# Attention with sinks and two MLPs on one core: a 192-key window per half block in 64x64 score tiles, and a reordered first MLP tile

## The chip, the cores and the metric
One core of a Trainium2 chip. The metric is the device time of one execution in microseconds (us); lower is better. TensorE (PE) does the matmuls, VectorE (DVE), ScalarE (ACT) and GpSimd (POOL) the rest, SyncE (SP) issues the transfers.

## What is computed
```
q, k, v: (2, 8, 768, 64); n_sink = 4; window = 128
scores = q @ k.T / 8
keep   = (key < 4) or (0 <= query - key < 128)
a      = exp(scores - max) / (sum + 1e-9)          # over the kept keys
x      = (a @ v) as (1536, 512)                    # tokens x (heads * 64)
h      = x @ w_in_1                                # 2048 wide
g      = (a0 + a1 h + a2 h^2 + a3 h^3) / (1 + |b0||h| + |b1| h^2 + 1e-6)
x      = g @ w_out_1                               # 512 wide
out    = (relu(x @ w_in_2))^2 @ w_out_2            # (1536, 512), fp32
```

## The kernel before
**Attention.** The 12 blocks (2 batches of 6) hold 128 queries each. The 8 heads of a block are 4 pairs, so there are 48 pairs; a step `s` of each engine's loop does two of them, and later stages lag: step s scores pairs s and s+1, turns (transposes) s-4 and s-3, weighs (values) s-6 and s-5. `SLOTS` is 55, so steps 48 to 54 only drain. `scores` (L402) takes one fp32 matmul per head, 64 rows of the array by 128 queries, the two heads of a pair in the two halves of the rows; its 264 columns are the keys of the previous and of the own block, each followed by the 4 sink keys, which `k_f` carries for every block. `mask_scores` (L795, VectorE) adds the mask, writes the row to `p_sb` and its maximum to `nmax`; `exp_pair` (L625, ScalarE) does the exponential; `turn_p` (L434) transposes 128 columns at a time; `copy_turned` (L636, ScalarE) copies to `pt_sb`; `weigh_values` (L444) multiplies by the values in 128x64 tiles, one per half of the queries; a column of ones in `v_sb` gives the sum. In the 8 blocks with two blocks before them (`FAR`), the sink columns of all heads are packed apart (`p_cat`: L677, L872), transposed once (`turn_sinks`, L471), copied (L863) and weighed by two matmuls (`weigh_sinks`, L480) against a block-diagonal table `vs_sb` built at the start (L343 to L358, L691, L884). The first block of a batch has only its own 128 keys. `normalise` (L780) divides into `xn`, `turn_x` (L493) transposes it, L686 and L878 split it into `x_hi` and `x_lo`; `X_SLOTS` puts block i at step 4(i+2)+2.

**The MLPs.** 48 tiles each (3 chunks of 512 tokens by 16 of 128 hidden). `up` (L501) is 12 matmuls of 512 columns, `down1_tile` (L534) and `down2_tile` (L555) 12 each, every one a product of the hi and lo parts in fp32r. Between up and down, ScalarE runs `head`, `invert` and `cast_g`, VectorE `make_q`, `make_p`, `finish_g` and `split_g`. The first four up tiles are woven into steps 48, 50, 52 and 54; `down1_tile(0)` uses four banks, the fourth of which also holds transposed x, and waits there for the last `x_lo`. After that, down and up tiles alternate.

**Order.** All order is written by hand: each engine runs its queue as it stands and waits on counting semaphores. SP's queue loads keys and queries of block i, values of block i-1, then two weight tiles of the ring `raw` (L292 to L298). GpSimd builds the masks and the sink table, then splits weight tiles into hi and lo (L368). `wo` lies partly over attention's buffers; the first `FREE` = 5 tiles of it don't, so tile `FREE` waits for the last `x_lo`.

Of the kernel before, what the change touches and what calls it, by code (L numbers as in the profile page):

```python
# [20 lines left out]
def sink_attention_two_mlps(nc: bass.Bass, n_sink, q_f, k_f, v_t, v_sink, w_in_1, w_out_1,  # L21
# [14 lines left out]
    D = v_t.shape[2] // HEADS  # L36
    VD = D + 2
    NS = n_sink
    SEG = BLK + NS
# [11 lines left out]
    KB = 4  # L51
    SLOTS = PAIRS_ALL + 7
    QB = 3
    PB = 2
    PTB = 4
    SR = HEADS * NS
# [3 lines left out]
    with ctx:  # L60
# [19 lines left out]
        k_sb = sb("k_sb", [128, KB, PAIRS, SEG], scope=att)  # L80
        q_sb = sb("q_sb", [128, QB, PAIRS, BLK], scope=att)
        v_sb = sb("v_sb", [128, KB, HEADS, VD], scope=att)

        vs_raw = sb("vs_raw", [3 * SR, BATCH, VD], scope=att)
        own_head = sb("own_head", [3 * SR, HEADS], scope=att)
        vs_f = sb("vs_f", [3 * SR, BATCH, HEADS, VD], scope=att)
        vs_sb = sb("vs_sb", [3 * SR, BATCH, HEADS, VD], f32r, scope=att)
        ident = sb("ident", [128, 128], scope=att)
        mask = sb("mask", [128, 6, 2, SEG], bf16, scope=att)
        p_sb = sb("p_sb", [128, PB, HEADS, 2, SEG], scope=att)  # L90
        pt_sb = sb("pt_sb", [128, PTB, 2, 2, BLK], scope=att)
        p_cat = sb("p_cat", [128, 3, SR], f32r, scope=att)
        pst_sb = sb("pst_sb", [3 * SR, BLK], f32r, scope=att)
# [11 lines left out]
        FREE = 5  # L105
# [19 lines left out]
        k_in = [sem(f"k_in{i}") for i in range(KB)]  # L125
        v_in = [sem(f"v_in{i}") for i in range(KB)]
        first_in = [sem(f"first_in{j}") for j in range(4)]
        vs_cast, vs_split = sem("vs_cast"), sem("vs_split")
        vs_in = sem("vs_in")
# [5 lines left out]
        vs_ready = sem("vs_ready")  # L135
# [10 lines left out]
        ps_cast = sem("ps_cast")  # L146
        ps_ready = sem("ps_ready")
        ps_turned = sem("ps_turned")
        pst_ready = sem("pst_ready")
        o_done = sem("o_done")  # L150
# [56 lines left out]
        def window(i):  # L207

            c = i % KB
            if i % NT == 0:  # L210
                return slice(c, c + 1), (c,), 0
            if c:
                return slice(c - 1, c + 1), (c - 1, c), 1
            return slice(0, KB, KB - 1), (0, KB - 1), 0


        MASK_KIND = {}
        for i in range(NB):
            MASK_KIND.setdefault((min(i % NT, 2), window(i)[2]), len(MASK_KIND))

        CONSTS = 3 + sum(2 + (t == 1) + (t > 0) for t, _ in MASK_KIND)
        VS_STEPS = 2 + 3 * 2 + BATCH


        FAR = [i for i in range(NB) if i % NT >= 2]


# [762 lines left out]
```

## Time and profile before

| | |
|---|---|
| runs | 626.66 us median of 3 (625.12 to 632.25) |
| the profiled execution | 629.69 us, span 628.0 us |
| PE / DVE / ACT / POOL busy | 98% / 62% / 51% / 22% of the span |
| chain that ended last | PE 94%, of it the MLP matmuls (L530, L548, L570) 83% |
| granted TensorE clock, mean | 0.995 of 2.4 GHz |
| DMA | 30.12 MB, mean 48 GB/s |

The share of an engine is time in which an instruction of it was under way. Matmuls overlap, so a mean duration is longer than what one adds; the chain of waits gives what a stage adds. PEld is the loading of weights, which runs beside the matmuls.

### The profile page before, as it was taken

Reading aid. Unit: us, or ns where it says so; the run is one execution under the profiler, and the core shown is the slowest. Engines: PE = TensorE matmul, PEld = TensorE weight load, DVE = VectorE, ACT = ScalarE, POOL = GpSimd, SP = SyncE. Lnnn points to the kernel's source line nnn. Section 1 sums busy time; section 2 is a strip of 40 time slices with the busy share of each in tenths; the row PEclk is TensorE's granted clock in tenths of the full one; section 3 lists DMA queues with packets and bytes.
Section 4 is the critical chain, followed back from the end, with each engine's and each line's share of the span. In section 5 each row is a group of like instructions: output and inputs, shape, how many; then the busy total and the mean of one; then the engine's idle time right before and its main releaser. Section 6 shows DMA issues by size and latency. Waiting matters only on the chain.

```text
span 628.0 us, 9175 instructions
## 1 busy us (share of the span) xinstructions
PE 615.2 (98%) x3471; PEld 505.8 (81%) x3471; DVE 388.9 (62%) x747; ACT 319.4 (51%) x578; POOL 137.6 (22%) x148
## 2 busy tenths in 40 slices
PE   8899997999999999999999999999999999999997
PEld 6688886888888888888888888888888888888886
DVE  4778756999987999879998854444332222322222
ACT  5788874788666777657777532222222112222221
POOL 5735511332000000000002478885100000000000
PEclk9999999899999999999999999999999999999999
DMA  7846520211000000000000133331010000010001
GB/s 204 247 145 205 151 88 1 67 51 52 18 1 0 1 1 2 0 1 0 1 1 18 51 87 98 98 91 30 1 67 2 1 0 1 25 43 0 1 0 68
DMA packets 27742, 30.12 MB, mean 48 GB/s; under 512 B 14641, under 2 KB 15153, under 8 KB 27697
## 3 DMA queue, kind: packets, MB, share of 16 engines
q1 hardware_dynamic: 27696, 29.52, 15.5%
q8 instruction: 28, 0.46, 0.3%
q14 instruction: 18, 0.14, 0.1%
HBM read 26.36 MB, written 3.15 MB: 47 GB/s over the span
## 4 chain that ended last, share of the span: by engine, by line
PE 94%; DVE 2%; ACT 1%; SPq 1%; DMA 1%; issue 1%; ACTq 0%
PE ps L530 41%; PE ps L548 21%; PE ps L570 21%; PE ps L467 3%; PE ps L416 3%; PE ps L441 3%; DMA k_sb<-in_k_f_dram 1%; PE ps L497 1%; PE ps L489 1%; SPq L287 0%; ACT x_hi L686 0%; SPq L283 0%; ACT p_sb L634 0%; DVE vs_sb L884 0%; DVE qs L822 0%
## 5 line engine op out<-in xcount | busy, mean ns | idle before, releaser
L530 PE MATMUL ps<-x_hi,wi_hi 128*128 128x512 f32 x384 | 150.1, 391 | 0.0
L530 PE MATMUL ps<-x_hi,wi_lo 128*128 128x512 f32 x384 | 150.1, 391 | 0.0
L530 PE MATMUL ps<-x_lo,wi_hi 128*128 128x512 f32 x384 | 149.4, 389 | 0.0
L921 DVE TENSOR_TENSOR g_lo<-pv,g_hi 128x512 fp32r<-128x512 f32 x48 | 35.5, 740 | 171.8 <-ACT g_hi L749 171.8
L749 ACT ACTIVATE g_hi<-pv 128x512 fp32r<-128x512 f32 x48 | 30.4, 633 | 198.3 <-PE ps L570 190.4
L548 PE MATMUL ps<-g_hi,wo 128*128 128x512 f32 x384 | 127.7, 394 | 3.2 <-DVE g_lo L896 3.2
L570 PE MATMUL ps<-wo,g_hi 128*128 128x512 f32 x384 | 126.0, 390 | 0.0
L548 PEld LDWEIGHTS ps<-g_hi,wo 128*128 128x128 f32 x384 | 72.8, 190 | 18.6 <-issue 3.4
L530 PEld LDWEIGHTS ps<-x_lo,wi_hi 128*128 128x128 f32 x384 | 72.5, 189 | 15.3
L530 PEld LDWEIGHTS ps<-x_hi,wi_hi 128*128 128x128 f32 x384 | 72.2, 188 | 15.1
L530 PEld LDWEIGHTS ps<-x_hi,wi_lo 128*128 128x128 f32 x384 | 72.1, 188 | 15.0
L570 PEld LDWEIGHTS ps<-wo,g_hi 128*128 128x128 f32 x384 | 72.1, 188 | 15.0
L548 PE MATMUL ps<-g_lo,wo 128*128 128x512 f32 x192 | 75.4, 393 | 0.0
L570 PE MATMUL ps<-wo,g_lo 128*128 128x512 f32 x192 | 74.7, 389 | 0.0
L383 POOL TENSOR_SCALAR wi_hi<-raw 128x512 fp32r<-128x512 f32 x32 | 19.9, 621 | 223.2 <-PE ps L548 195.9
L707 ACT ACTIVATE g_hi<-pv 128x512 fp32r<-128x512 f32 x48 | 30.4, 633 | 48.6 <-DVE pv L847 28.1
L385 POOL TENSOR_TENSOR wo<-raw,wo 128x512 fp32r<-128x512 f32 x32 | 43.8, 1370 | 33.5 <-DVE g_lo L896 31.6
L385 POOL TENSOR_TENSOR wi_lo<-raw,wi_hi 128x512 fp32r<-128x512 f32 x32 | 47.8, 1495 | 2.7
L917 DVE TENSOR_TENSOR pv<-qs 128x512 f32<-128x512 f32 x48 | 48.3, 1006 | 0.0
L548 PEld LDWEIGHTS ps<-g_lo,wo 128*128 128x128 f32 x192 | 36.5, 190 | 7.9
L570 PEld LDWEIGHTS ps<-wo,g_lo 128*128 128x128 f32 x192 | 36.2, 189 | 7.7
L812 DVE CUSTOM_DVE_ANT_0 p_sb<-ps,mask 128x264 f32<-128x264 f32 (+1 forms) x96 | 34.0, 404 | 13.6 <-PE ps L416 9.7
(68 smaller groups left out, 781.0 us busy)
## 6 DMA issues: line engine op xcount, KB each, us to landing
raw<-in_w_in_dram SPq DMA_DIRECT2D x32, 256.0 KB, 2.8
raw<-in_w_out_dram SPq DMA_DIRECT2D x32, 256.0 KB, 2.7
v_sb<-in_v_t_dram SPq DMA_DIRECT2D x12, 256.0 KB, 3.3
out_dram<-raw SPq DMA_DIRECT2D x12, 256.0 KB, 2.3
k_sb<-in_k_f_dram SPq DMA_DIRECT2D x11, 264.0 KB, 4.4
q_sb<-in_q_f_dram SPq DMA_DIRECT2D x11, 256.0 KB, 4.5
k_sb<-in_k_f_dram SPq DMA_DIRECT2D x2, 132.0 KB, 2.4
q_sb<-in_q_f_dram SPq DMA_DIRECT2D x2, 128.0 KB, 2.4
```

The costliest lines, as they stand in the source:

```text
L383: nc.gpsimd.tensor_scalar(hi, raw[:, n % RAWS, :], 1.0, 0.0, ALU.mult, ALU.add).then_inc(w_hi, 1)
L385: nc.gpsimd.tensor_tensor(lo, raw[:, n % RAWS, :], fl(hi), ALU.subtract).then_inc(w_lo, 1)
L416: last = nc.tensor.matmul(ps[:, s_bank(2 * p + a), 0:len(slots) * cols].rearrange("p (j k) -> p j k", k=cols), q_sb[rows, i % QB, g, :], k ...
L441: last = nc.tensor.transpose(ps[:, bank, c:c + BLK], p_sb[:, i % PB, 2 * g + a, j, 0:BLK], ident[:])
L530: last = nc.tensor.matmul(ps[:, bank, :], wt[:, f, w], xt[:, d, t], start=(k == 0), stop=(k == 3 * KT - 1))
L548: last = nc.tensor.matmul(ps[:, j, :], wt[:, w], gt[:, n % 2, :], start=(f == 0 and k == 0), stop=(f == FT - 1 and k == 2))
L570: last = nc.tensor.matmul(ps[:, j, :], gt[:, n % 2, g], wt, start=(f == 0 and k == 0), stop=(f == FT - 1 and k == 2))
L707: nc.scalar.activation(g_hi[:, n % 2, :], pv[:, n % 2, :], ACT.Copy).then_inc(ghi_done, 1)
L749: nc.scalar.activation(g_hi[:, n % 2, :], pv[:, n % 2, :], ACT.Copy).then_inc(ghi2_done, 1)
L812: nc.vector.tensor_tensor_reduce(out=p_sb[:, i % PB, h].rearrange("p j k -> p (j k)")[:, 0:n], in0=ps[:, s_bank(2 * p + a), 0:n], in1=mask ...
L917: nc.vector.tensor_tensor(pv[:, n % 2, :], r, r, ALU.mult).then_inc(sq2_done, 1)
L921: nc.vector.tensor_tensor(g_lo[:, n % 2, :], pv[:, n % 2, :], fl(g_hi[:, n % 2, :]), ALU.subtract).then_inc(glo2_done, 1)
```

## The change
- Keys: `k_sb` holds all 6 blocks of a batch side by side, the sink keys apart in `ks_sb`. Each half (64 queries) of a block is scored against the 192 keys that its window can touch, in 64x64 tiles (half by head): 4 matmuls of 192 columns a pair and 4 of 4 columns for the sinks. The row in `p_sb` is 196 wide.
- Values: `v_sb` holds, for each block, four parts: 128 keys from the start of either half's window, and the last 64 keys of each with the 4 sinks under them. They come in four transfers a block (one for the first of a batch), 66 wide a head; GpSimd writes the ones after landing. Weighing takes 4 matmuls a head as before; the second part has 68 rows.
- The packing, transposing and weighing of the sinks, and their table, go.
- First block of a batch: scores in 8 tiles of 64 columns a pair, two transposes of 64 columns per head instead of one of 128, values in three steps per head instead of two.
- Masks: three kinds of 196 columns, built by four selections over half the rows each.
- Tail: all four first up tiles stand right after the scores' place in steps 48 to 54; `head(0)` and `invert(0)` precede the copies of the turned scores; `head(1)` moves two steps earlier; `make_p(0)` moves behind the normalisation of block 10. The normalisation, cast and split of block 11 move from step 54 into MLP tile 2 on VectorE and ScalarE; its `turn_x` keeps its place. `FREE` is 4, and ScalarE's casts of output weights start at tile 2.

```diff
@@ SP: loads
             def load_v(i):
...
-                if i >= KB - 1:
-                    sp.wait_ge(pv_done, PAIRS * (i - KB + 2))
...
+                if i >= VB:
+                    sp.wait_ge(pv_done, PAIRS * (i - VB + 1))
+                first = t * BLK
+                if t > 0:
+                    for j in range(2):
+                        r = first - BLK + j * HB
+                        sp.dma_start(v_sb[:, u, j], v_t[b, r:r + BLK, :].rearrange("p (h d) -> p h d", d=VD)).then_inc(v_in[u], 16)
+                    sp.dma_start(v_sb[HB:LAST, u, 2:4],
+                                 v_t[b, 0:NS, :].rearrange("p (h d) -> p h d", d=VD).unsqueeze(1).broadcast_to([NS, 2, HEADS, VD])).then_inc(v_in[u], 16)
+                sp.dma_start(v_sb[0:HB, u, 2:4],
+                             v_t[b, first:first + BLK, :].rearrange("(j p) (h d) -> p j h d", j=2, d=VD)).then_inc(v_in[u], 16)
...
             load_qk(1)
+            sp.dma_start(ks_sb[:], k_sink).then_inc(ks_in, 16)
             load_v(0)
-            for part in range(3):
-                sp.dma_start(vs_raw[part * SR:(part + 1) * SR, :, 0:D], v_sink.rearrange("b p d -> p b d")).then_inc(vs_in, 16)
-            load_v(1)
@@ GpSimd
+            for half in range(2):
+                rows = slice(HB * half, HB * (half + 1))
+                nc.gpsimd.affine_select(out=mask[rows, :, 0:WIN], in_=mask[rows, :, 0:WIN], compare_op=ALU.is_gt, fill=MASKED, base=0,
+                                        pattern=[[0, 3], [1, WIN]], channel_multiplier=-1).then_inc(consts, 1)
...
+            def set_ones(i):
+                pool.wait_ge(v_in[i % VB], v_loads(i))
+                nc.gpsimd.memset(v_sb[:, i % VB, :, :, D:VD], 1.0).then_inc(v_ones, 1)
...
+            for i in range(1, NB):
+                set_ones(i)
                 while w < min(FT + FREE, 2 * (i - 1)):
                     split_weights(*W_ORDER[w])
@@ TensorE
+                def score(a, half, c, keys):
+                    rows, outs = slice(D * a, D * (a + 1)), slice(HB * half, HB * (half + 1))
+                    return nc.tensor.matmul(ps[outs, s_bank(2 * p + a), c:c + keys.shape[1]], q_sb[rows, i % QB, g, outs], keys[rows],
+                                            start=True, stop=True)
+
+                if t == 0:
+                    for half, c, k in ((0, BLK, 0), (1, HB, 0), (0, HB, HB), (1, BLK, HB)):
+                        for a in range(2):
+                            last = score(a, half, c, k_sb[:, g, k:k + HB])
+                else:
+                    for half in range(2):
+                        k = (t - 1) * BLK + half * HB
+                        for a in range(2):
+                            score(a, half, 0, k_sb[:, g, k:k + WIN])
+                    for half in range(2):
+                        for a in range(2):
+                            last = score(a, half, WIN, ks_sb[:, b, g, :])
                 last.then_inc(scored, 1)
...
+                parts = ((HB, BLK), (BLK, WIN)) if i % NT == 0 else ((0, BLK), (BLK, COLS))
...
+                    if i % NT == 0:
+                        steps = ((0, 1, HB, 2), (1, 0, HB, 2), (1, 1, HB, 3))
+                    else:
+                        steps = ((0, 0, BLK, 0), (1, 0, BLK, 1), (0, 1, LAST, 2), (1, 1, LAST, 3))
+                    for n, (half, part, keys, v) in enumerate(steps):
...
-                if s in (PAIRS_ALL, PAIRS_ALL + 2, PAIRS_ALL + 6):
-                    up(0, (0, 1, 2, 3)[(s - PAIRS_ALL) // 2])
+                if s >= PAIRS_ALL:
+                    up(0, (s - PAIRS_ALL) // 2)
@@ ScalarE
                 invert(n)
+                if n == 2:
+                    x_cast(NB - 1)
                 if n < NTILE - 1:
                     head(n + 1)
-                if n + FREE + 1 < FT:
-                    cast_out_weights(n + FREE + 1)
+                if n >= 2 and n + FREE < FT:
+                    cast_out_weights(n + FREE)
@@ VectorE
             for n in range(1, NTILE):
+                if n == 2:
+                    normalise(2 * NB - 2)
+                    normalise(2 * NB - 1)
                 make_q(n)
                 split_g(n - 1)
+                if n == 2:
+                    x_split(NB - 1)
```

## Rows read from the trace of the kernel before

**Rows 1.** Busy us of each engine by stage (instructions), granted clock, DMA share, GB/s
```profile
0.00:13.77 13.77, 10.70 (x79) 8.07 (x80) 5.31 (x35) 8.37 (x21) 7.32 (x29) 1.00 0.65 176
13.77:30.66 16.89, 14.23 (x153) 11.08 (x154) 12.79 (x46) 11.07 (x25) 12.99 (x14) 0.90 0.87 264
30.66:87.45 56.79, 56.79 (x812) 46.29 (x812) 44.72 (x201) 48.17 (x114) 27.37 (x29) 1.00 0.55 166
87.45:114.18 26.73, 23.01 (x185) 18.64 (x186) 15.09 (x30) 13.30 (x25) 4.77 (x4) 0.94 0.06 13
114.18:628.00 513.82, 510.47 (x2244) 421.67 (x2243) 310.96 (x438) 238.51 (x396) 85.15 (x73) 1.00 0.08 26
```
**Rows 2.** Chain that ended last, middle stretch: start us, us added, engine, line
```profile
46.92 0.65 PE ps L416 x8
...
54.51 0.59 PE ps L441 x4
...
58.41 0.62 PE ps L467 x16
...
65.39 1.09 PE ps L416 x8
66.49 1.02 PE ps L441 x8
67.51 1.08 PE ps L467 x32
...
82.17 0.12 PE ps L489
...
85.49 0.11 PE ps L477
...
86.04 0.33 PE ps L489
```
**Rows 3.** Timeline of TensorE in two narrow windows, from 65.30 us: start, us
```profile
65.33 0.49 PE L416 MATMUL ps<-k_sb,q_sb 64*128 64x264 f32 x2
...
65.33 0.71 PE L416 MATMUL ps<-k_sb,q_sb 64*128 64x264 f32 x4
```
**Rows 4.** Timeline of the start-up, rows of PE, SP and DVE
```profile
7.72 1.16 PE L416 MATMUL ps<-k_sb,q_sb 64*128 64x264 f32 x8
...
13.77 1.16 PE L416 MATMUL ps<-k_sb,q_sb 64*128 64x264 f32 x8 [1.81 <-DMA k_sb<-in_k_f_dram]
...
29.11 0.29 PE L477 MATMUL ps<-ident,p_cat 128*96 128x128 f32 x1 [2.05 <-DVE xn L792]
...
4.31 2.05 SPq L287 DMA_DIRECT2D vs_raw<-in_v_sink_dram  x3
...
8.16 0.43 SPq L262 DMA_DIRECT2D k_sb<-in_k_f_dram  x1
...
24.30 1.14 DVE L872 TENSOR_TENSOR p_cat<-p_sb,p_cat 128x32 fp32r<-128x32 f32 x1 [0.36 <-ACT p_cat L677]
25.47 1.61 DVE L884 TENSOR_TENSOR vs_sb<-vs_f,vs_sb 32x1056 fp32r<-32x1056 f32 x1
```
**Rows 5.** Timeline: the masks on POOL, and DVE's first scores behind them
```profile
0.95 1.42 POOL L313 MEMSET mask<- 128x1584 bf16 x1
...
2.85 0.55 POOL L320 TENSOR_SCALAR_AFFINE_SELECT mask<-mask 128x128 bf16<-128x128 bf16 x2
...
4.97 0.29 DVE L812 CUSTOM_DVE_ANT_0 p_sb<-ps,mask 128x128 f32<-128x128 f32 x1 [3.68 <-POOL mask L338]
```
**Rows 6.** Tail: the first down tile (timeline and chain), and VectorE's pace per tile
```profile
109.61 0.47 PE L548 MATMUL ps<-g_hi,wo 128*128 128x512 f32 x1 [3.18 <-DVE g_lo L896]
...
109.61 4.57 PE ps L548 x12
...
114.92 0.69 DVE L896 TENSOR_TENSOR g_lo<-pv,g_hi 128x512 fp32r<-128x512 f32 x1
...
119.81 0.69 DVE L896 TENSOR_TENSOR g_lo<-pv,g_hi 128x512 fp32r<-128x512 f32 x1
```

More of the change, by code:

```diff
@@ L55, in sink_attention_two_mlps @@
     PTB = 4
-    SR = HEADS * NS
     RAWS = 4
@@ L205, in out_tile, with v_loads @@
             return raw[:, n % RAWS, :]
[L207 to L225, printed above, removed]
+        def v_loads(i):
+            return sum(16 if j % NT == 0 else 64 for j in range(i % VB, i + 1, VB))
+        CONSTS = 10
         X_SLOTS = [PAIRS * (i + 2) + 2 for i in range(NB)]
@@ L387, in _ @@
             w = 0
-            for i in range(2, NB):
+            for i in range(1, NB):
+                set_ones(i)
                 while w < min(FT + FREE, 2 * (i - 1)):
@@ L409, in scores @@
                 if i > 0 and g == 0:
-                    pe.wait_ge(k_in[i % KB], loaded(i, KB))
+                    pe.wait_ge(k_in[t], loaded(i, NT))
                     pe.wait_ge(q_in[i % QB], loaded(i, QB))
+                    if i == 1:
+                        pe.wait_ge(ks_in, 16)
                 if 2 * p + 1 >= S_RING:
                     pe.wait_ge(masked, 2 * p + 2 - S_RING)
-                for a in range(2):
-                    rows = slice(D * a, D * (a + 1))
-                    last = nc.tensor.matmul(ps[:, s_bank(2 * p + a), 0:len(slots) * cols].rearrange("p (j k) -> p j k", k=cols),
-                                            q_sb[rows, i % QB, g, :], k_sb[rows, blocks, g, 0:cols], start=True, stop=True)
+                def score(a, half, c, keys):
[11 more added lines that the diff above has]
+                            score(a, half, 0, k_sb[:, g, k:k + WIN])
+                    for half in range(2):
+                        for a in range(2):
+                            last = score(a, half, WIN, ks_sb[:, b, g, :])
                 last.then_inc(scored, 1)
@@ L460, in weigh_values @@
                     c = (h % 4) * VD
-                    for j, slot in enumerate(slots):
-                        end = i not in FAR and h % 4 == 3 and j == len(slots) - 1
-                        for t in range(2):
-                            rows = slice(64 * t, 64 * (t + 1))
-                            last = nc.tensor.matmul(ps[rows, bank, c:c + D + 1], pt_sb[:, p % PTB, a, j, rows], v_sb[:, slot, h, 0:D + 1],
-                                                    start=(i not in FAR and h % 4 == 0 and j == 0), stop=end, skip_group_check=True)
@@ new lines, in weigh_values @@
+                    for n, (half, part, keys, v) in enumerate(steps):
+                        rows = slice(HB * half, HB * (half + 1))
+                        last = nc.tensor.matmul(ps[rows, bank, c:c + D + 1], pt_sb[0:keys, p % PTB, a, part, rows],
+                                                v_sb[0:keys, i % VB, v, h, 0:D + 1], start=(h % 4 == 0 and n < 2),
+                                                stop=(h % 4 == 3 and n >= len(steps) - 2), skip_group_check=True)
+                last.then_inc(pv_done, 1)
@@ L578, in _ @@
             pe.wait_ge(idle_ready, 1)
-            keep_busy(10, O_BANK)
+            for n in range(10):
+                c = n % 2 * 256
+                nc.tensor.matmul(ps[:, T_BANKS[n // 2 % 2], c:c + 256], idle[:, 0:128], idle[:], start=True, stop=True)
             for s in range(0, SLOTS, 2):
@@ L954 @@
     n_sink = int(inputs["n_sink"])
-    assert int(inputs["window"]) == 128 and 3 * n_sink * heads <= 128
+    assert int(inputs["window"]) == 128 and n_sink <= 64
     def in_tiles(w):
```

262 lines of the change are left out of this document (77 added, 185 removed).

## Prediction
> **What bounds the kernel now.** First the table of busy time by stage [rows 1]. From 30.7 to 87.5 us TensorE is busy for all 56.79 us (ScalarE 48.17, VectorE 44.72), and from 114.18 to the end for 510.5 of 513.8 us at full clock. The MLP stage of 513.8 us issues the same matmuls before and after the change, so I carry it over unchanged. Only the first 114.18 us can move: a start-up (to 32.13, where the chain reaches the scores of block 4), a middle in which TensorE alone sets the pace (32.13 to 87.45), and a tail in which the first MLP tile is woven into the last attention work (87.45 to 114.18).
>
> Next the chain of waits [rows 2]. A step (two pairs of heads) costs 1.09 us of scores, 1.02 us of transposes and 1.08 us of values. A stage with half the instructions isn't half as long: 0.59 us for 4 transposes against 1.02 for 8, 0.62 for 16 value matmuls against 1.08 for 32. So a change of stage costs about 0.16 us once, and past that a transpose costs 0.107 us and one pair's 16 value matmuls 0.46 us. Each fp32 matmul is two instructions in the trace.
>
> **Scores.** Before, a pair is 4 instructions of 264 columns; a step's 8 take 1.09 - 0.16 = 0.93 us, 0.465 a pair, while 264 columns at 2 cycles each and 2.4 GHz are 0.22 us. So two of the four run at once. The trace says the same directly: the first two matmuls start together (2 of them inside 0.49 us), the next two 0.32 us later [rows 3]. Two instructions of one tile can't run at once, so they belong to the two heads, although head 0's matmul (two instructions) stands ahead of head 1's in the code: a tile's second instruction doesn't hold up the other tile. I take it that four 64x64 tiles do likewise. After, each tile gets two instructions of 192 columns (0.16 us each) and two of 4 columns. A short one can't be done before its weights are loaded; the nearest row is a value instruction (64 weight columns, 65 moving), 0.46/8 = 0.058 us for two side by side, which I take as upper bound. A pair is then 2 x 0.16 + 2 x 0.055 = 0.43, with some ns between starts 0.44 us: hardly less than 0.465. A step gains also about 0.05 us on a first weight load of 64 instead of 128 columns, and ends with a 4-column matmul instead of a long one. I take 0.97 us for 1.09, -0.12 a step. Bounds: 0 (if the 16 instructions of a pair cost 0.029 us each, the rate of the value stage) and -0.3 (if the short ones cost nothing). The Trainium skill (TensorEngine Tiling (Array Packing), Instruction Overhead) states that a matmul of one moving column takes as long as one of 60; by it the short ones would be about 25 ns each in their tile, below the weight-load bound, and the sum would be the same.
>
> **Sinks.** The change drops, for 8 of 12 blocks, one transpose of the packed sinks (0.11) and two matmuls (0.33 and 0.12) [rows 2]: 0.56 us a block. Six such blocks and bits fall into the middle: 6 x 0.44 + 6 x 0.12 = -3.4 us. Their keys now ride in columns that are transposed and weighed anyway (68 instead of 64 columns: no further instruction). That 68 columns or rows cost no change of stage I read from the 96-row matmuls, which follow 128-row transposes at their plain 0.11 to 0.12 us.
>
> **First block of each batch.** Two transposes per head instead of one: 8 for 4 a step, +0.43 us; values in three steps per head instead of two, the second half's tile with two: 0.46 us more a step; scores 0.61 for 0.65. Two steps of block 6 lie in the middle: 2 x (0.43 + 0.46 - 0.04) = +1.7 us. Bounds: none of it seen (0), or the 64-column transposes at twice the price (+3.4).
>
> Middle: 14 x -0.12 = -1.7, sinks -3.4, block 6 +1.7: **-3.4 us**. VectorE and ScalarE get shorter operations (196 columns for 264) and lose the packing of sinks, so their 45 and 48 us fall further than TensorE's 56.8 and still hide. ScalarE's copies for block 6 write 512 columns for 256: hidden.
>
> **Start-up.** TensorE waits 1.81 us at 13.77 for the keys of block 2 and 2.05 us before 29.11 [rows 4]; the clock is 0.90 of 2.4 GHz over this stage, that is at 1.2 GHz after the first wait, worth 0.10 x 16.9 = 1.7 us. The first wait goes: the keys were issued at 8.16 behind three sink-value loads (2.05 us on SP's queue) and the values of block 1, all of which now come later or not at all, less one small sink-key load; the keys are issued near 6. The second wait goes too: what stood before VectorE's next scores was the sink packing (1.14) and the split of the sink values (1.61). Against this: GpSimd builds the masks with four selections of 576 elements; at the rate of a 128-element one (0.27 us for each) and a shorter memset, the masks are ready near 5.9 instead of 4.97 us [rows 5], +0.9; block 0 costs +1.7 as block 6 does, half of it under other waits. Block 1's scores then start near 8.6 instead of 7.72; five and a half steps follow at TensorE's pace (0.97 + 1.02 + 1.08 = 3.07 each, less where a stage is still empty, and twice 0.44 for x), 18.3 us, to 26.9; with 0.5 for small waits TensorE reaches block 4 near 27.4 instead of 32.1: **-4.7 us** (bounds -2 and -6).
>
> The values now come in four transfers (0.83 MB a block for 0.26), SP spends about 1.8 us more on issuing them, and GpSimd fills the ones behind each landing, ahead of its weight tiles. Total added 5.7 MB; at the start-up's 264 GB/s for a share of 0.87, or 303 at full share, 19 us of transfer over 85 us, on a share of 0.55 in the middle and 0.87 in the start-up [rows 1]. A block's values are issued about four steps (13 us) before they are weighed and land in 3 to 6 us; queries and keys behind them have the like. I cost it at nothing; if that cover is gone, the wait stands in front of the scores or values of a block, a few us each.
>
> **Tail.** From the start of the first up tile: four up tiles (2.86 each), three turns and four value stages with no sink matmul and no wait between: 17.2 us of TensorE. Then the last x transposes wait, for the last normalisation is now behind tile 1's work on VectorE: x of block 10 split by 11.1, finishing tile 0 2.1, tile 1 from make_q to finish_g 4.9 (the per-tile pace, between the two g_lo rows of [rows 6]), two normalisations 1.5: 19.6. TensorE stands 2.4 us instead of the 3.18 us before 109.61 [rows 6]. The first down tile runs three of its four banks and waits for the last x split (make_q of tile 2 0.8, split of g 0.7, ScalarE's invert and cast beside it, x split 0.7: 23.1), so it ends at 23.8. If the clock falls again as it did before, when the tile took 4.57 instead of 2.73 us, part of that hides under this second wait; I add 0.8: 24.6 instead of 26.73, **-2.1 us** (bounds -3 and 0). Weights of the down tiles 4 on are split once x is done, over 10 us ahead of need: nothing.
>
> **Sum.** -4.7 - 3.4 - 2.1 = -10.2. The profiled span becomes 628.0 - 10.2 = 617.8, its execution 619.5 for 629.69. The runs' median is 626.66, 3.0 below the profiled execution; applied to it: 616.5 us.
>
> **Rivals.**
> (a) *A part only* (24%): the mechanism holds but the 64-column transposes cost double in both first blocks, the 16 instructions of a pair give no gain, or late values and masks eat half the start-up: +1.7, +2.4, +2.5. Some of them give -3 to -8, 619 to 624 us. For it: start-up transfers near their ceiling. Against it: steady steps in the middle with slack.
> (b) *Two tiles at a time* (11%), the other side. If matmuls start strictly in the order of the code, a tile's second instruction blocks the next tile, and four tiles overlap only pairwise: 4 x 0.16 for the long ones, 8 short ones two by two 4 x 0.055: 0.86 us a pair where I count 0.44. 40 pairs lie on TensorE: 40 x 0.42 = +17, so -10.2 + 17 = +7: 633 us. It decides from 10.2/40 = 0.26 us more a pair on. Against it: the joint start in [rows 3]. The Trainium skill (TensorE: Matmul & The Clock Gate, Part 3, What overlaps and what doesn't) states that matmuls are strictly first in, first out, which would give this case; the trace of the two-tile scores speaks against it.
> (c) *Values gate the blocks* (6%): every block waits 1 to 2 us for its four transfers or for GpSimd's ones behind them: +10 to +20, 626 to 637 us.
> (d) *No visible change* (3%): the start-up's chain only moves elsewhere and block 0 and 6 eat the rest.
> The forecast itself has 56%: 612 to 619.
>
> **How the numbers follow.** The range 612 to 623.5 takes the forecast and most of (a); it leaves out (b), (c) and (d). What a measurement tells from no change is about 1%, 6.3 us: faster is below 620.4. Faster: forecast and two thirds of (a), 0.72. Slower, over 632.9: half of (b) and most of (c), 0.10. The rest 0.18.
>
> **What the profile after would show.** Score stages of near 0.97 us in the chain, with 32 instructions each; four score matmuls starting within some ns (right) or stages near 1.9 us (b). Block 6's transposes near 1.0 and its values near 1.1 us a step, more if 64 columns cost double. No wait for k_sb near 10 us and none of 2 us before 30. A wait of about 2.4 us at the last x transposes and one below 1 us inside the first down tile. A wait of values for GpSimd or a transfer would prove (c). The prediction is wrong if a step in the middle without x transposes takes more than 3.2 us, or if the start-up still ends after 30 us.

## The result and the profile after

| | before | after |
|---|---|---|
| median of 16 runs each | 630.29 us (624.82 to 632.57) | 623.57 us (621.92 to 630.95) |
| ratio | | 0.9926 [0.9899, 0.9953] |
| profiled execution, its span | 629.69, 628.0 | 622.89, 621.1 |
| PE / DVE / ACT / POOL busy, whole span | 98 / 62 / 51 / 22% | 98 / 62 / 50 / 22% |

The change gains 0.7%, 3 to 6 us, where 10.2 were forecast. The two profiled spans differ by 6.9 us. The 16 times before fall in two groups, 7 from 624.82 to 626.66 us and 9 from 630.27 to 632.57; after, 15 lie between 621.92 and 625.64 and one at 630.95. So short executions (medians 626.17 and 623.44) gain 2.7 us, and the rest of the gain is that long ones are rarer.

The first table of stages after answers to [rows 1]; the columns are the same, and the borders are the start of block 4's scores, of the first up tile and of the fifth.

```profile
0.00:12.18 12.18, 11.00 (x169) 9.49 (x171) 4.67 (x34) 6.34 (x16) 4.42 (x15) 1.00 0.63 180
12.18:28.36 16.18, 14.50 (x316) 13.14 (x319) 8.72 (x47) 12.33 (x32) 4.04 (x6) 1.00 0.97 287
28.36:81.79 53.43, 52.09 (x1170) 47.39 (x1169) 35.21 (x185) 42.91 (x105) 30.01 (x40) 1.00 0.92 258
81.79:106.01 24.22, 22.29 (x181) 18.00 (x182) 16.32 (x33) 16.32 (x29) 6.72 (x8) 0.93 0.16 46
106.01:621.10 515.09, 511.52 (x2245) 421.31 (x2243) 318.69 (x433) 235.32 (x392) 90.99 (x77) 1.00 0.09 27
```

| stage | before | after | measured | forecast |
|---|---|---|---|---|
| to block 4's scores | 32.13 | 28.36 | -3.8 | -4.7 |
| to the first up tile | 55.3 | 53.4 | -1.9 | -3.4 |
| to the fifth up tile | 26.7 | 24.2 | -2.5 | -2.1 |
| the rest of the MLPs | 513.8 | 515.1 | +1.3 | 0 |

The before column is the one profile that stood ahead of the prediction; a second profile of the same kernel, below, has other numbers in two of the four stages.

**Attention.** The chain of waits shows the steps of the middle as forecast: scores in 16 matmuls (32 records, since an fp32 matmul is two), turns, values. A piece shorter than its stage (0.89 + 0.12) has the first matmuls of the next stage beside the last of the one before. At 60.41 stands something that [rows 2] don't have.

```profile
56.97 0.89 PE ps L378 x19
57.86 1.02 PE ps L414 x8
...
59.32 1.08 PE ps L440 x32
60.41 1.07 issue
61.48 1.06 PE ps L378 x24
```

Four 64x64 tiles run together: in TensorE's timeline of one scores stage, the long ones stand in two groups of eight records (a pair's four matmuls of 192 columns, two records each) of 0.56 and 0.53 us; the short ones of the sinks follow each, 0.24 a group, overlapped by the next. The trace has the first records of the four tiles starting within 0.02 us, their second ones 0.2 us later, and the next pair 0.46 us behind the first.

```profile
28.29 0.56 PE L378 MATMUL ps<-k_sb,q_sb 64*64 64x192 f32 x8
28.67 0.24 PE L378 MATMUL ps<-ks_sb,q_sb 64*64 64x4 f32 x8
28.75 0.53 PE L378 MATMUL ps<-k_sb,q_sb 64*64 64x192 f32 x8
```

**The wait at 60.41** ends with block 9's queries. They are issued at 54.13 and land 7.3 us later, at 61.4 (SP's timeline, then the line on the landing in the answer for that transfer alone). Block 11's, issued at 70.26, land at 75.0 and cost 0.27 us. The DMA share of this stage is 0.92 where it was 0.55 [rows 1].

```profile
53.51 0.57 SPq L237 DMA_DIRECT2D k_sb<-in_k_f_dram  x1
54.13 0.62 SPq L240 DMA_DIRECT2D q_sb<-in_q_f_dram  x1
```

```profile
DMA to landing us min/median/max: 7.3/7.3/7.3
```

**The start-up** has two stops of TensorE, in the middle of a stage and with no other engine in them (chain of waits):

```profile
13.92 1.12 issue
15.04 0.28 PE ps L378 x3
...
20.79 0.54 PE ps L378 x10
21.33 0.67 issue
```

Counts of instructions up to these two places, in the columns of [rows 1]:

```profile
0.00:15.03 15.03, 12.84 (x219) 11.13 (x220) 5.32 (x38) 8.77 (x21) 4.42 (x15) 1.00 0.71 200
0.00:22.00 22.00, 19.14 (x344) 16.85 (x345) 9.23 (x57) 14.19 (x34) 4.58 (x16) 1.00 0.83 240
```

Matmuls and weight loads add to 439 and to 689. The experiments' kernels stop at the same counts: attn_only (below) at these two and again at 938, here its row. twice_short, with more short matmuls a step, is then at another place of the work; it stops at 440 and 693, here the second:

```profile
0.00:28.80 28.80, 25.16 (x469) 22.22 (x469) 13.77 (x81) 19.70 (x48) 8.47 (x21) 1.00 0.84 241
```

```profile
0.00:21.06 21.06, 16.59 (x346) 14.76 (x347) 7.87 (x52) 11.13 (x27) 4.60 (x16) 1.00 0.80 221
```

Counted with TensorE's semaphore instructions, which these columns leave out, the stops stand behind instruction 449 and behind counts a multiple of 256 above it (705, 961, 1473, and 2753 and 3009 in twice_short). The profile's queue 8 holds instruction transfers of 16 KB each, and their number follows TensorE's instructions, one for 256 of them: 28 transfers for 7,127 instructions before, 32 for 8,312 after, 30 for 7,672 in no_short, 35 for 8,952 in twice_short. In the traces of all runs 18 stops of over 0.3 us stand at such a count, and each ends 1.3 to 1.6 us after such a transfer ended (after: 13.58 and 15.04 us, 20.65 and 22.00). In the kernel before, every transfer ended 4.0 us or more before TensorE came to its count. So TensorE stops where the next transfer of its own instructions has come late. No run changed these transfers themselves, and why one of them starts late (in twice_short the second starts at 18.65, when TensorE already stands) is not shown.

**Tail.** The first of the two waits forecast is there, 1.93 us for the last normalisation (VectorE to 100.97, chain of waits). The second, inside the first down tile, can't be seen in this execution: the granted clock is 0.5 from 101.53 to 104.95 us, the tile takes 4.33 us, and the last `x_lo` (104.24) is done under it. phase (below), at full clock, has it, here its timeline behind the chain.

```profile
100.53 0.44 DVE xn L727
...
101.01 0.66 PE ps L449 x4
101.68 4.33 PE ps L500 x12
106.01 2.74 PE ps L482 x12
```

```profile
103.42 0.50 PE L500 MATMUL ps<-g_hi,wo 128*128 128x512 f32 x1 [0.56 <-DVE x_lo L782]
```

**The MLPs' 1.3 us.** In tiles 3 to 12, `make_q` takes 1.79 us for 0.75, beside GpSimd's subtraction for an output weight tile. VectorE then needs 5.80 us a tile (144.43 to 150.23), and four of TensorE's down tiles take 2.95 to 3.01 for 2.73, three of them with 0.1 us of waiting before; one at 141.5 takes 2.78. That adds up to 1.3 us. The timelines of the two engines, and TensorE in the chain of waits:

```profile
144.25 1.42 POOL L344 TENSOR_TENSOR wo<-raw,wo 128x512 fp32r<-128x512 f32 x1 [4.39 <-ACT wo L647]
144.43 1.79 DVE L751 SCALAR_TENSOR_TENSOR qs<-qs,cf,qa 128x512 f32<-128x512 f32 x1
150.23 1.78 DVE L751 SCALAR_TENSOR_TENSOR qs<-qs,cf,qa 128x512 f32<-128x512 f32 x1
```

```profile
147.01 2.95 PE ps L500 x12
```

### The profile page after: what moved, and what is told of

It is laid out like the page before. It is cut to its first block, busy times and chain, and to the rows that moved or that the text cites. A ratio compares the mean times of both kernels' runs of the same rounds, so it can differ in the third digit from the quotient of the medians.

```text
span 621.1 us, 10329 instructions
## 1 busy us (share of the span) xinstructions
PE 611.4 (98%) x4071; PEld 509.3 (82%) x4071; DVE 383.6 (62%) x729; ACT 313.2 (50%) x570; POOL 136.2 (22%) x144
## 3 DMA queue, kind: packets, MB, share of 16 engines
HBM read 31.91 MB, written 3.15 MB: 56 GB/s over the span
## 4 chain that ended last, share of the span: by engine, by line
PE 97%; DVE 1%; issue 1%; ACT 0%
PE ps L482 41%; PE ps L500 22%; PE ps L522 21%; PE ps L414 4%; PE ps L440 4%; PE ps L378 4%; PE ps L449 1%; PE ps L360 0%; PE ps L533 0%; DVE pv L776 0%; DVE qs L772 0%; DVE qs L769 0%; DVE xn L727 0%; DVE pv L761 0%; DVE g_lo L808 0%
## 5 line engine op out<-in xcount | busy, mean ns | idle before, releaser
L522 PE MATMUL ps<-wo,g_lo 128*128 128x512 f32 x192 | 74.7, 389 | 0.0
L344 POOL TENSOR_TENSOR wo<-raw,wo 128x512 fp32r<-128x512 f32 x32 | 45.5, 1425 | 41.4 <-ACT wo L647 39.5
L751 DVE SCALAR_TENSOR_TENSOR qs<-qs,cf,qa 128x512 f32<-128x512 f32 x48 | 46.2, 963 | 3.8 <-ACT qs L599 3.8
```

The costliest lines, as they stand in the source:

```text
L344: nc.gpsimd.tensor_tensor(lo, raw[:, n % RAWS, :], fl(hi), ALU.subtract).then_inc(w_lo, 1)
L522: last = nc.tensor.matmul(ps[:, j, :], gt[:, n % 2, g], wt, start=(f == 0 and k == 0), stop=(f == FT - 1 and k == 2))
L751: nc.vector.scalar_tensor_tensor(out=qs[:, u, :], in0=qs[:, u, :], scalar=cf[:, 5:6], in1=qa[:, u, :], op0=ALU.mult, op1=ALU.add).then_inc ...
```

## The experiments

Times in the table are medians; the kernel before ran beside each group: 630.45 us beside the first four, 626.13 beside the next four, 627.25 beside the last four. Ratios are to it. The four stages are those of the table above, from the profiled execution.

| run | us | ratio | to block 4 | middle | tail | MLPs |
|---|---|---|---|---|---|---|
| phase | 620.50 | 0.9866 [0.9785, 0.9947] | 28.97 | 51.9 | 23.5 | 513.8 |
| attn_only | 623.58 | 0.9903 [0.9869, 0.9937] | 29.38 | 53.2 | 26.25 | 513.8 |
| tail_only | 628.41 | 0.9985 [0.9946, 1.0024] | 28.79 | 55.3 | 24.8 | 514.8 |
| less_v | 622.12 | 0.9883 [0.9814, 0.9951] | 28.29 | 51.9 | 24.2 | 515.1 |
| before_again | 626.73 (one) | | 30.04 | 55.3 | 25.05 | 514.6 |
| no_short | 623.10 | 0.9917 [0.9880, 0.9953] | 26.75 | 55.95 | 24.2 | 515.1 |
| twice_short | 631.05 | 1.0056 [1.0019, 1.0093] | 32.51 | 58.6 | 24.2 | 515.1 |
| late_weights | 621.12 | 0.9898 [0.9832, 0.9965] | 29.64 | 52.4 | 23.5 | 513.9 |
| phase_again | 620.86 | 0.9895 [0.9851, 0.9940] | 29.81 | 56.9 | 24.2 | 513.8 |
| keys_early | 621.74 | 0.9919 [0.9887, 0.9952] | 29.36 | 52.9 | 23.5 | 513.8 |
| no_short_keys_early | 616.33 | 0.9827 [0.9789, 0.9864] | 25.14 | 51.1 | 23.5 | 513.8 |
| wide_sinks | 630.16 | 1.0036 [1.0005, 1.0068] | 29.89 | 60.6 | 24.2 | 513.7 |

### phase: GpSimd's subtraction one g_lo later

```diff
                 if m == 1 and f > FREE:
-                    pool.wait_ge(glo_done, f - FREE)
+                    pool.wait_ge(glo_done, f - FREE + 1)
```

> The changed kernel, with one edit: GpSimd's lo split of an output weight tile waits for one g_lo more, so that it starts behind VectorE's make_q instead of together with it. In the changed kernel make_q takes 1.79 us in tiles 4 to 12 of MLP 1, always where GpSimd's split (1.42 us) runs; VectorE then needs 5.80 us a tile against TensorE's 5.46. Theory A (the two engines hold each other up when these two operations meet): make_q goes back to 0.75 us, VectorE to about 4.9 us a tile, and the MLP stage from 515.1 to 513.8 us, the span from 621.1 to about 619.8. Rival B (it is where qs and qa lie, or VectorE's own order): make_q stays near 1.8 us and nothing moves.

620.50 us, 3.1 under the changed kernel. The MLPs are back at 513.8. VectorE's timeline:

```profile
144.36 0.68 DVE L759 TENSOR_TENSOR pv<-ps,pv 128x512 f32<-128x512 f32 x1
144.58 1.30 POOL L344 TENSOR_TENSOR wo<-raw,wo 128x512 fp32r<-128x512 f32 x1 [3.59 <-DVE g_lo L808]
145.08 0.75 DVE L761 SCALAR_TENSOR_TENSOR pv<-pv,cf,ps 128x512 f32<-128x512 f32 x1
147.86 0.75 DVE L751 SCALAR_TENSOR_TENSOR qs<-qs,cf,qa 128x512 f32<-128x512 f32 x1
```

The subtraction now lies beside the two operations that take one input from PSUM and slows none; `make_q`, whose two inputs both lie in SBUF, is 0.75 us again. So the +1.3 us comes from where GpSimd's subtraction fell. The Trainium skill (SBUF — State Buffer, Who interferes with whom) has both halves of it: a VectorE instruction with two SBUF inputs contends with a GpSimd instruction that reads SBUF, one with at most one does not, and who comes first holds the pair for the whole instruction. Here `make_q` started 0.18 us behind GpSimd, which then ran for another 1.24 us, and took 1.04 us more: the trace agrees to 0.2 us. This run also had no wait for queries in the middle, and no fallen clock in the tail; that part is luck. Of the 3.1 us, 1.3 are shown to be the edit's.

### attn_only and tail_only: one half of the change each

attn_only keeps the new attention and puts the tail back (`FREE` stays 4, casts run one tile earlier, as before):

```diff
-                if s >= PAIRS_ALL:
+                if s in (PAIRS_ALL, PAIRS_ALL + 2, PAIRS_ALL + 6):
                     up(0, (s - PAIRS_ALL) // 2)
...
-                if n >= 2 and n + FREE < FT:
-                    cast_out_weights(n + FREE)
+                if n + FREE + 1 < FT:
+                    cast_out_weights(n + FREE + 1)
```

> The changed attention with the tail of the kernel before: order of up tiles, head, make_p and the last normalisation, cast and split as before; output weights are cast as before, with FREE at 4. If the parts add up: TensorE reaches the first up tile at about 81.8 us as in the changed kernel; the tail takes 26.0 us (26.7 before, less the sink work in it) instead of 24.2. GpSimd's splits wait for a g_lo again, so theory A expects the MLP stage at 513.8 us: span about 621.6. Rival B expects 515.1: 622.9.

tail_only is the kernel before with the new tail, `FREE` still 5. Of its edit, the casts:

```diff
-                if n + FREE + 1 < FT:
-                    cast_out_weights(n + FREE + 1)
+                if n >= 2 and n + FREE < FT:
+                    cast_out_weights(n + FREE)
```

> The kernel before, with only the new tail (up tiles first, head and invert ahead of the copies, the last normalisation, cast and split inside MLP tile 2, output weights cast from tile 2 on). Expected of the parts: first up tile at 87.4 us as before, tail about 24.6 us instead of 26.7. The splits of output weights follow ScalarE's cast directly, so theory A expects the slow make_q and an MLP stage of about 515 us: span 628.0 - 2.1 + 1.3 = 627.2. Rival B (place of qs and qa in the new attention's memory): MLP stage 513.8, span 625.9.

The attention alone gives the whole ratio (0.9903), the tail alone nothing that can be told (0.9985). The tail stage gains about 2 us at a fallen clock (26.25 with the old, 24.2 with the new) and 1.5 at full clock (25.05 in before_again, 23.5 in phase), and the MLPs give 1.0 to 1.3 back: in tail_only `make_q` is slow as well, with the old attention. The tail brings the fault and the attention has no part in it. Nor has `FREE`: attn_only has 4 of it and 513.8 us, tail_only 5 and 514.8, so of the tail's edits it goes with the later cast, which now releases GpSimd ([4.39 <-ACT wo L647] above). The row of `make_q` in tail_only, least, median and longest in ns:

```profile
L824 DVE SCALAR_TENSOR_TENSOR qs<-qs,cf,qa x11: 745/1789/1796, 112.5 to 169.7; 128x512 f32<-128x512 f32 x11
```

tail_only says something of the start-up too, for its attention is the old one. It waits 1.43 us for the keys of block 2, but the clock doesn't fall behind that, and it comes to block 4's scores at 28.79 us, where four executions with the new attention (after, attn_only, phase, phase_again) come at 28.36 to 29.81. In the columns of [rows 1]:

```profile
0.00:28.79 28.79, 25.40 (x267) 19.59 (x267) 17.20 (x85) 20.80 (x49) 19.70 (x42) 1.00 0.80 241
```

### less_v: fewer bytes

```diff
-                    for j in range(2):
-                        r = first - BLK + j * HB
-                        sp.dma_start(v_sb[:, u, j], v_t[b, r:r + BLK, :].rearrange("p (h d) -> p h d", d=VD)).then_inc(v_in[u], 16)
```

> The changed kernel without the two transfers of 128 value rows per block: these rows of the value buffer are zeros, so the output leaves out most of the values. Transfers in attention fall from about 0.83 to 0.28 MB of values a block; every instruction of TensorE stays. In the changed kernel TensorE stands 1.12, 0.67, 1.07 and 0.27 us with nothing to wait for. Theory C (its own instructions come late, because their transfer queues behind the values): these four gaps vanish, the first up tile comes about 3 us earlier, at 78.7 us, and the span is about 618.0 us. Rival D (TensorE simply uses instructions faster than they can be fetched, whatever the load): the gaps stay within some tenths, span 621.

With zeros for the values of the first part, the DMA share of the middle falls from 0.92 to 0.70 and the middle takes 51.93 us without a wait: so the load of the value transfers is what makes queries late. The missing wait alone wouldn't show it, for phase has none either, with all its transfers. The margin does: block 9's queries land 6.8 us before its first scores here (53.5 and 60.3 us), and 0.1 us before them in phase (60.8 and 60.9). In the start-up nothing is gained: TensorE stands 1.01 us at block 2's scores and 1.14 us at 689 matmuls and loads again, so the theory that fewer bytes bring the code in time falls for this amount.

### before_again: the kernel before, unchanged

> The kernel before, unchanged, for a second profile. The profile that the prediction was worked out on has a granted clock below 1 at 14.9 us and, with it, VectorE operations of the sink table that took 1.1 to 1.6 us and 2 us of waits for them. Theory: these come and go from one execution to the next, and account for most of the distance between the executions near 625.5 and those near 630. If this profile is one of the short executions, it shows no fallen clock near 15 us and starts block 4's scores (step 16) one or more us before 32.1 us, with middle, tail and MLP as before. Rival: the difference lies in the MLP tiles; then the start-up ends at 32 us again and the MLP span differs by several us. If it is one of the long executions, it looks like the first and tells nothing.

Its stages, in the columns of [rows 1]:

```profile
0.00:30.04 30.04, 27.07 (x267) 20.84 (x267) 18.21 (x85) 20.76 (x49) 21.34 (x44) 1.00 0.81 240
30.04:85.35 55.31, 55.31 (x780) 45.01 (x779) 42.97 (x196) 46.70 (x111) 26.30 (x28) 1.00 0.54 165
85.35:110.40 25.05, 21.34 (x186) 17.43 (x186) 13.44 (x28) 13.30 (x25) 4.38 (x4) 1.00 0.03 9
110.40:625.00 514.60, 510.82 (x2245) 421.65 (x2243) 312.65 (x439) 238.60 (x396) 85.61 (x74) 1.00 0.09 26
```

The same code starts block 4's scores 2.1 us earlier and its tail is 1.7 us shorter, both at full clock; its MLPs are 0.8 longer, with one slow operation of VectorE in the tail's last tile. The 1.81 us wait before 13.77 [rows 4] is not there, but nothing is won by that: block 1's scores start at 9.97 us instead of 7.72, and block 2's at 14.17 instead of 13.77. The 2.1 us are won behind them, where the first profile has the clock at 0.5 from 14.93 to 18.34 us. The 52 executions of this kernel beside the experiments say the same: the 16 at a mean clock of 1.000 took 624.7 to 627.4 us, the 11 at 0.992 or less 632.3 to 632.6. Against this profile the change gains 1.7 us in the start-up, 1.9 in the middle and 0.8 in the tail and loses 0.5 in the MLPs, 3.9 in the span. The forecast had counted what one execution of before had lost as work that the change removes.

### no_short and twice_short: the price of a 4-column matmul

```diff
@@ no_short
-                        k = (t - 1) * BLK + half * HB
+                        k = min((t - 1) * BLK + half * HB, (t + 1) * BLK - COLS)
                         for a in range(2):
-                            score(a, half, 0, k_sb[:, g, k:k + WIN])
-                    for half in range(2):
-                        for a in range(2):
-                            last = score(a, half, WIN, ks_sb[:, b, g, :])
+                            last = score(a, half, 0, k_sb[:, g, k:k + COLS])
@@ twice_short
+                    for _ in range(2):
```

> Leaves the sink keys out of the scores: a pair's four matmuls of 4 columns are gone, and the four long ones are 196 columns wide, so that four of the keys in each row are other ones than the reference's. Everything else is the changed kernel's. Theory (short matmuls take TensorE's time though nothing is in them: in fp32 they are limited by loading weights): a scores stage takes about 0.80 us for 0.99, 20 stages of the FAR and second blocks -0.19 each, together -3.8 us: about 619.8 for 623.6, less the luck of the waits. Rival (the short ones run beside the long ones of the next pair, and the stage is bound by the columns): the stage stays within 0.03 of 0.99 and the time within 1 us. TensorE's gaps that follow its instruction count: if they come from late instructions, they stand before TensorE's instructions 449 and 705 again (two records per matmul pair counted as before), so at a later step than in the changed kernel, and not at 13.9 and 21.3 us; if they belong to a place of the work (a block's first scores, a slot), they stay at that place.

> The changed kernel with each sink-key score matmul of 4 columns issued twice, same place, same values: 16 more instructions for TensorE in every step that scores two pairs. Theory (each costs its weights' loading): the scores stage grows by what the other run loses, about +0.19, to 1.18 us; 20 stages, +3.8 us, and the gaps for late instructions come at earlier steps and one more in number, +1: about 628.5 for 623.6. Rival (they are hidden): within 1 us of the changed kernel.

One scores stage of no_short, then one of twice_short (chain of waits):

```profile
45.90 0.82 PE ps L378 x16
```

```profile
28.74 1.23 PE ps L378 x42
```

0.82, 0.99, 1.23: each of the eight short matmuls of a step costs 0.02 to 0.03 us of TensorE. That theory holds, its time doesn't (623.10 us for 619.8), nor do the stops come back at 449 and 705 instructions (one of 0.33 us stands at 1473): no_short gained 1.6 us in the start-up, where both stops are gone, and its middle is 2.5 us longer than the changed kernel's. TensorE's timeline of no_short at block 11, whose queries landed at 74.7:

```profile
74.78 1.24 PE L378 MATMUL ps<-k_sb,q_sb 64*64 64x196 f32 x10 [2.60 <-issue]
```

A faster TensorE ran into the transfers, and the clock fell to 0.5 behind this wait. twice_short lost 7.5 us where 4.9 were expected: 0.24 us a stage, and stops of 2.55, 1.21 and 0.95 us, each a multiple of 256 instructions behind the first, with a fallen clock behind the longest.

### late_weights: weight tiles two blocks later

```diff
-                while n < min(FT + FREE, 2 * (i - 1)):
+                while n < min(FT + FREE, 2 * (i - 3)):
```

The same line is changed in GpSimd's loop, and GpSimd's subtraction is held back as in phase.

> GpSimd's split held back by one tile, as in the earlier run that brought 620.5 us, and the weight tiles of the MLP are loaded and split two blocks later, none before block 4: at the start-up's load 4 to 6 tiles of 0.26 MB less of the 6 MB, and four tiles more to split between 78 and 90 us. Theory (the remaining 1 us gap of TensorE in the start-up and the late keys come from transfers that queue behind each other): block 4's scores start about 1 us earlier than 28.4, the DMA share of the start-up falls below 0.75, no wait for keys anywhere in the attention, 619 us. Rival (the gaps are the fixed price of fetching instructions, whatever the load): the start-up stays within 0.3 us of the earlier run's and the time at 620.5. Against both: the four tiles that GpSimd now splits beside the tail's VectorE work slow that down; then the first four up tiles and turns take more than 23.5 us, up to +2, and the time is 621 to 622.5.

621.12 us, no gain on phase. No step waits for queries, as the theory had it, but the start-up is no shorter: the DMA share from 12.0 to 29.6 us is 1.08 and not below 0.75, the second stop is 1.48 us, and the clock falls behind it, which stretches a turn from 1.02 to 1.90 us:

```profile
20.24 1.48 issue
21.72 1.13 PE ps L378 x13
22.86 1.90 PE ps L414 x8
```

The four tiles that GpSimd now splits beside the tail cost nothing (23.5).

### phase_again, keys_early and no_short_keys_early

> The changed kernel with GpSimd's splits held back by one tile, unchanged from the run that gave 620.5 us, so that the three kernels beside it have it from the same hour (the kernel before had 630.4 us in one hour and 626.1 in another). Theory: 620.5 us, span 618.2, MLP from the fifth up tile on 513.9 us, two gaps of 0.7 to 1.1 us before TensorE's instructions 449 and 705. Rival: the 3 us on the changed kernel were partly luck of the start-up; then it is above 622.

The median is the earlier one's, but this profile is of the longest of five executions (626.49), and worth more for that: it shows how an execution becomes long. The queries of block 2, issued at 6.94, land 7.5 us later (5.8 in phase), TensorE stands 1.91 us and the clock falls to 0.54 in the 3.7 us after; two more waits for queries follow, which end at 50.6 (0.89) and 65.2 (1.59), and behind the second the clock falls again.

```profile
12.62 1.91 issue
14.53 1.83 PE ps L378 x24
16.36 1.86 PE ps L414 x8
```

The columns of [rows 1], for the stretch behind that wait:

```profile
14.53:18.22 3.69, 3.69 (x42) 3.24 (x44) 1.98 (x11) 0.60 (x1) 0.16 (x1) 0.54 1.07 341
```

keys_early issues a block's keys and queries one place earlier:

```diff
+            load_qk(2)
             for i in range(2, NB):
-                load_qk(i)
                 load_v(i - 1)
+                if i + 1 < NB:
+                    load_qk(i + 1)
```

> The same with the keys and queries of block i+1 issued behind the values of block i-1 and ahead of the weight tiles, so some 12 us ahead of their use in place of 7. Same transfers, same sum of bytes. Theory (the keys of blocks 9 to 11 come late by 0 to 3 us from run to run because they are issued behind weight tiles that wait for GpSimd, which waits for values): no wait for keys at any block's first scores, the middle (block 4's scores to the first up tile) 51.9 us every time, 620.0 to 620.5 us. Rival (the transfers as a whole are too slow): waits appear at the values or keys all the same, and the time is no better than phase_again's. The start-up may lose up to 0.5 us, since block 3's keys now stand ahead of block 1's weights and no later.

No step waits for keys or queries any more, yet the time is 0.9 us over phase_again, within what these runs can tell. Its middle has 1.0 us over 51.9 in small delays, and its start-up a third stop, 1.28 us before the 939th instruction. no_short_keys_early puts both together:

> Leaves the sink keys out of the scores, as no_short does (the four long matmuls of a pair take four wrong keys each), with GpSimd's splits held back and the keys issued early. no_short lost 3.4 us to keys of blocks 10 and 11 that came late and so gained nothing in the middle (56.0 us). Theory: with the keys early, the 20 stages of 0.82 us for 0.99 count in full: middle 51.9 - 13 x 0.17 = 49.7, and -0.17 x 5 more in the start-up: about 3.2 us under keys_early, 617.3. Rival (the transfers' sum over the attention is the floor): the waits move to the values, the first up tile starts near 80.9 us as in the earlier run, and the time is that of keys_early within 1 us.

616.33 us, 5.4 under keys_early where 3.2 were expected. The start-up takes 25.14 us, 4.2 less: 0.9 for the short matmuls, 2.7 for the three stops, which are gone with the instructions, and some small waits. The middle gains 1.9: 14 stages by 0.17 are 2.4, and a new wait takes 1.07 of it. TensorE's and GpSimd's timelines:

```profile
62.09 0.16 POOL L320 MEMSET v_sb<- 128x64 f32 x1 [3.52 <-DMA v_sb<-in_v_t_dram]
62.35 0.86 PE L439 MATMUL ps<-v_sb,pt_sb 128*64 128x65 f32 x22 [1.07 <-ACT pt_sb L586]
```

ScalarE, which the row names, had long been done; TensorE went on when GpSimd had written the ones into the values, for whose transfer it had waited 3.52 us. The values are the next to come late, at a DMA share of 0.99.

### wide_sinks: sinks in 64x128 tiles

```diff
-                    for half in range(2):
-                        for a in range(2):
-                            last = score(a, half, WIN, ks_sb[:, b, g, :])
+                    for a in range(2):
+                        rows = slice(D * a, D * (a + 1))
+                        last = nc.tensor.matmul(ps[:, s_bank(2 * p + a), WIN:COLS], q_sb[rows, i % QB, g, :],
+                                                ks_sb[rows, b, g, :], start=True, stop=True)
```

> A version that may beat all: keys_early with the sink keys scored in 64x128 tiles, one matmul per head for all 128 queries in place of one per head and half: 2 short matmuls a pair for 4, results the same. Theory (a short fp32 matmul costs the loading of its weights, 0.17 us for 8 in a stage): half of them, but with twice the columns of weights each: stage between 0.90 and 0.99; 16 instructions fewer for TensorE per step move the gaps for late instructions later. 619 us. Rival (the wide tile can't run beside the narrow ones and waits for all four): the stage grows to 1.1 or more and the time to 622 or over.

The rival holds: 630.16 us. One scores stage takes 1.61 us for 0.99, with half the short matmuls (chain of waits; L380 the 64x64 tiles, L394 the wide ones):

```profile
25.73 0.48 PE ps L380 x8
26.22 0.32 PE ps L394 x4
26.54 0.49 PE ps L380 x8
27.02 0.32 PE ps L394 x4
```

14 stages by 0.62 are 8.7 us; the middle is 8.6 longer than phase's. The four wide matmuls of a step take 0.64 us, and the eight long ones around them still 0.97, for 0.82 with no short ones between. The Trainium skill (TensorEngine Tiling (Array Packing), Key Properties) says that a change of the tiling mode drains TensorE; this trace agrees.

## Why the prediction missed

The direction held, and so did the costs of the stages in the middle and the tail; the base, the start-up's gain and two terms put at nothing did not. The time, 623.57 for 616.5, lies just above the range. Of the 7.1 us, 3.4 are in the profiled executions, 3.0 in the base, and 0.7 because the median after lies above its profiled execution and not below it.

- **Base** (failed). "Applied to it: 616.5" took a gain worked out on an execution of 629.69 us off a median of 626.66. Part of that gain, above all the fallen clock in the start-up, belongs to the long executions only. The execution of before_again, 626.73 us, has no fallen clock: from it the change gains 3.9 in the span, and the ratio of many runs is worth 4.7 us. The median of 3 was itself low, the one of 16 is 630.29; without the shift the forecast would have been 619.5. The sign of it stood in [rows 1], a clock of 0.90 and 0.94 in the two stages.
- **Start-up**, -4.7 (failed: -3.8 against the profile before, -1.7 against before_again, -0.4 against tail_only). Without the two stops it is 26.6 us, for the 26.9 of stages in the forecast. One term that failed is "0.5 for small waits", which measured 1.8: the attention has 1,200 more matmuls and loads than before, and their supply had no term, nor a rival. The other is what the two waits and the clock were worth: the old start-up takes 28.8 and 30.0 us at full clock, not 32.1. Both waits did go: VectorE keeps TensorE waiting for no more than 0.2 us now, and the masks let its first operation start at 5.45 us (forecast 5.9). The "18.3 us" from block 1's to block 4's scores is 0.5 more than its own terms add up to (5.5 x 3.07 and 0.88 are 17.8); the run took 18.4 without the stops, which is luck.
- **Middle**, -3.4 (mis-sized: -1.9). "I cost it at nothing" failed: queries of blocks 9 and 11 came late by 1.07 and 0.27 us, and less_v shows that the value transfers are the cause. Rival (c) had the right resource and the wrong victim. The scores stage is 0.99, not 0.97, 0.3 us over 14. Block 6 came as forecast (turns 1.02, values 1.08, scores 0.62 us). With no wait the middle is 51.9, the forecast's number, so the sinks are worth some 3.7 us for 3.4: two misses of 0.3 cancel.
- **Four tiles at once** (right). Rival (b) fell: stages of 0.99 and not 1.9 us, a pair's four long matmuls (eight records) in 0.56 us. no_short, with long ones alone, fits four at a time: by the prediction's 2 cycles a column, two pairs of 2 x 0.163 us and 0.16 for the change of stage are 0.81 us (an estimate), measured 0.82.
- **Tail**, -2.1 (right, -2.5): the first wait came in its place with 1.9 us for 2.4, the second, 0.56 us, where the clock stays up, and the fallen clock in the down tile takes 4.33 us for the 4.57 before. The 17.2 us of TensorE came too (17.3), though its list has too many stages: the trace has three value stages and two turns beside the one of x, not four and three.
- **"Weights of the down tiles 4 on: nothing"** (failed: +1.3). It looked at whether the weights come in time and not at what GpSimd's subtraction meets. With the later cast it is released in front of `make_q` and not behind it. phase undoes exactly this.

The best version that computes the whole is phase, 0.9866 and 0.9895 in two comparisons for the change's 0.9926. By the medians it is some 3 us better; the intervals overlap, and 1.3 us of it are shown.

## What to carry to other kernels

Before you subtract a gain from a median, ask which kind of execution the profile was: waits of TensorE and fallen clocks that one execution shows and another doesn't are no work to be removed. Where a change multiplies small instructions or bytes in a stage that has little slack in transfers, give their supply a term of its own, instructions included, and expect that each microsecond won on TensorE brings the next late transfer nearer. When an engine off the path gets a new release point, check what it runs beside, not only whether it is in time.

## What was not expected of the hardware

- TensorE stops for its own code: 0.4 to 1.5 us each in the start-up, 2.55 in twice_short, at the same counts of instructions in six kernels (439, 689, 938 matmuls and loads), each time until 1.3 to 1.6 us after a 16 KB instruction transfer has ended. The DMA share was 0.78 to 0.90 over these start-ups, and 1.06 and 1.08 around the changed kernel's two stops (11 to 15 and 18.5 to 22 us).
- The granted clock fell to 0.5, 1.2 GHz, for some 3.4 us behind waits of TensorE of 1.48 (late_weights), 1.59 and 1.91 (phase_again), 1.81 (before), 2.55 (twice_short) and 2.60 us (no_short), and did not behind one of 1.43 (tail_only). Behind the tail's wait of 1.9 us it fell in seven profiles and stayed up in four (phase, late_weights, keys_early, no_short_keys_early); behind the old tail's 3.15 us it fell in before and attn_only and stayed up in before_again. What decides there is open.
- A VectorE operation of 0.75 us took 1.79 beside GpSimd's of 1.42, and again in each of ten tiles: the meeting did not drift apart.
